# Scatter, gather and gate projections moved one tile later in a kernel of top-k attention, routed experts and a gated MLP

**Profiler page.** One profiled execution on the slowest core, in us unless ns is written; L12 is line 12 of the kernel. 1 busy time (PEld: TensorE's weight loads), 2 busy tenths in 40 slices (PEclk: granted clock), 3 DMA queues, 4 the chain that ended last, 5 costly groups with the idle time before them and its releaser, 6 DMA issues.

```text
span 1319.6 us, 32435 instructions
## 1 busy us (share of the span) xinstructions
PE 1162.7 (88%) x13156; PEld 987.3 (75%) x13156; DVE 884.3 (67%) x1851; ACT 566.8 (43%) x1152; POOL 666.4 (51%) x455
## 2 busy tenths in 40 slices
PE   5778885899689997999799997999899998879998
PEld 3455554787579986888589986787789977659987
DVE  8999999977697689877387689776678430022210
ACT  5677764555443345545343345454542221111112
POOL 5977775877563348666463348564852130010013
PEclk9888877899799988999999988999999999999999
DMA  3654427699434352999334352998333388954411
GB/s 119 251 184 144 135 90 277 214 390 389 138 133 158 127 212 91 366 346 345 118 134 161 128 208 89 336 349 288 97 113 129 128 307 308 389 173 158 171 59 33
DMA packets 127199, 263.46 MB, mean 200 GB/s; under 512 B 8823, under 2 KB 25591, under 8 KB 126784
## 3 DMA queue, kind: packets, MB, share of 16 engines
q1 hardware_dynamic: 118240, 245.42, 51.9%
q0 software_dynamic: 3520, 11.52, 2.6%
q10 hardware_dynamic: 5280, 4.33, 1.1%
HBM read 233.33 MB, written 31.07 MB: 200 GB/s over the span
## 4 chain that ended last, share of the span: by engine, by line
PE 60%; issue 13%; DVE 8%; POOL 7%; DMA 7%; ACT 3%; SPq 0%; ACTq 0%; POOLq 0%; DVEq 0%
PE pC L1264 7%; PE pA L1252 7%; PE psTU L1189 4%; PE psTU L1173 3%; DVE wk L944 3%; DMA e<-in_w 3%; PE psS L1164 3%; POOL sc L583 2%; PE pC L1315 2%; PE pD L1315 2%; DVE m L935 2%; PE pD L1316 2%; PE pC L1316 2%; PE pC L1317 2%; PE pD L1317 2%
## 5 line engine op out<-in xcount | busy, mean ns | idle before, releaser
L583 POOL TENSOR_SCALAR sc<-sc,m 128x576 f32<-128x576 f32 x144 | 248.9, 1729 | 238.2 <-DVE m L935 155.3
L935 DVE MAX8 m<-wk 128x8 f32<-128x576 f32 x432 | 310.2, 745 | 0.1
L944 DVE MATCH_REPLACE8 wk<-m,wk 128x576 f32<-128x576 f32 x288 | 213.8, 742 | 0.0
L585 POOL TENSOR_TENSOR ex<-sc,ex 128x576 f32<-128x576 f32 x144 | 204.4, 1419 | 12.0
L1173 PE MATMUL psTU<-cs,ex 128*128 128x128 f32 x720 | 114.5, 293 | 64.9 <-POOL ex L585 62.6
L1173 PEld LDWEIGHTS psTU<-cs,ex 128*128 128x128 f32 x720 | 91.7, 151 | 96.3 <-POOL ex L585 84.4
L935 DVE MAX8 m<-sc 128x8 f32<-128x576 f32 x144 | 108.5, 754 | 78.7 <-ACT sc L666 78.0
L615 POOL TENSOR_TENSOR al<-a,ah 128x512 fp32r<-128x512 f32 x48 | 62.5, 1305 | 189.6 <-ACT ah L790 189.6
L677 ACT ACTIVATE pT<-psTU 128x640 f32<-128x640 f32 x144 | 101.5, 705 | 118.3 <-PE psTU L1173 115.5
L666 ACT ACTIVATE sc<-psS 128x576 f32<-128x576 f32 x144 | 93.8, 651 | 127.3 <-POOL ex L585 91.7
L1189 PEld LDWEIGHTS psTU<-vb,pT 128*64 128x64 f32 x2560 | 93.8, 146 | 55.3 <-ACT pT L677 31.1
(11 more groups left out here) (167 smaller groups left out, 2553.4 us busy)
## 6 DMA issues: line engine op xcount, KB each, us to landing
e<-in_w SPq DMA_DIRECT2D x120, 1024.0 KB, 8.8
wh<-wh_scratch SPq DMA_DIRECT2D x48, 512.0 KB, 3.6
wl<-wl_scratch SPq DMA_DIRECT2D x48, 512.0 KB, 4.5
more<-in_w SPq DMA_DIRECT2D x12, 1024.0 KB, 15.0
rq<-in_qx SPq DMA_DIRECT2D x32, 320.0 KB, 4.1
rk<-in_kx SPq DMA_DIRECT2D x32, 288.0 KB, 4.1
wh_scratch<-wh SPq DMA_DIRECT2D x12, 512.0 KB, 2.7
wl_scratch<-wl SPq DMA_DIRECT2D x12, 512.0 KB, 4.2
```

Of the source, the lines that this page charges most:

```text
L583: nc.gpsimd.tensor_scalar(sc[n % SB][:, :], sc[n % SB][:, :], m8[n % SB][:, TOPK - 1:TOPK], None, ALU.is_ge).then_inc(mask_ready, 1)
L585: nc.gpsimd.tensor_tensor(ex[n % 2][:, 0:S], sc[n % SB][:, :], ex[n % 2][:, 0:S], ALU.mult).then_inc(probs_ready, 1)
L935: nc.vector.max(m8[n % SB][:, 8 * r:8 * r + 8], (wk[n % 2] if r else sc[n % SB])[:, :]).then_inc(done, 1)
L944: nc.vector.match_replace(out=wk[n % 2][:, :], in_to_replace=m8[n % SB][:, 8 * r:8 * r + 8], in_values=(wk[n % 2] if r else sc[n % SB])[:, ...
```

**Starting point.**

| what | us or share |
|---|---|
| median of three runs (lowest, highest) | 1317.67 (1313.78, 1318.63) |
| the profiled execution, its own time | 1321.41 |
| its span in the profile | 1319.6 |
| PE busy, of the span | 1162.7 (88%) |
| VectorE (DVE) busy | 884.3 (67%) |
| GpSimd (POOL) busy | 666.4 (51%) |
| ScalarE (ACT) busy | 566.8 (43%) |
| mean granted TensorE clock | 0.944 |
| PE in the chain that ended last | 60% |
| PE busy in 485 to 520 us (routing and scatter of the second chunk) | 27.98 of 35 |
| PE busy in 520 to 636 us (its experts) | 111.17 of 116 |
| PE busy in 636 to 675 us (late tile's end, gather, additions, x transposes) | 30.60 of 39 |
| PE busy in 675 to 782 us (its gate units) | 103.60 of 107 |
| VectorE busy in 485 to 520 us | 33.04 of 35 |
| DMA share in 240 to 340, 520 to 636, 818 to 930 us (experts) | 0.94, 0.91, 0.83 |

**Reference program.**

```python
def _attn_ref(q, k, v):                     # q, k, v: 4 batches, 8 heads, 576 tokens, 64
    scores = scale * np.matmul(q, k.transpose(0, 1, 3, 2))
    kth = np.partition(scores, -32, axis=-1)[..., -32:-31]
    scores = np.where(scores >= kth, scores, -1000000000.0)
    scores = scores - np.max(scores, axis=-1, keepdims=True)
    attn = np.exp(scores)
    attn = attn / (np.sum(attn, axis=-1, keepdims=True) + 1e-09)
    return np.matmul(attn, v)

def _moe_ref(x, w_skip, w_gate, w1, w2):    # 2304 tokens of 512, 8 experts of 512x1024 and 1024x512
    do_compute = x @ w_skip > 0
    out = x.copy()
    xc = x[do_compute]
    logits = xc @ w_gate
    e_idx = np.argmax(logits, axis=1)
    ...
    for e in range(E):
        mask = e_idx == e
        h = np.maximum(xc[mask] @ w1[e], 0.0)
        y[mask] = gate_w[mask, None] * (h @ w2[e])
    out[do_compute] = xc + y
    return out

def _moe2_ref(x, w_gate, w_val, w_out):     # 512 -> 1536 -> 512
    g = x @ w_gate
    silu = g * (1.0 / (1.0 + np.exp(-g)))
    return silu * (x @ w_val) @ w_out
```

**Change tried.** The scatter is issued behind the masks of tiles 4 and 5 (three tiles, then two) where it was behind those of 3 and 4 (two, then three). The gather moves from tiles 23 and 24 to 24 and 25, the additions, the transposes of `x` and the gate units each one tile later, and the 24 gate units are spread over seven tiles (4, 4, 4, 3, 3, 3, 3) where they had eight. One part of the down projection leaves the expert tiles and the rest is shifted; the last expert result is stored one tile earlier in the order of ScalarE. The first rounding of a token tile for the down projection waits for the gate units of its third instead of all 24. In the tail two of those roundings are issued between the last gate units, and two parts of the down projection go ahead of the late experts.

```diff
-W_ADD, W_X, W_GATE = W_LATE + 2, W_LATE + 3, W_LATE + 6
-DOWN_AT = ((2, 3, 4, 5, W_EXP + 4, W_EXP + 12, W_LATE, W_LATE + 1, W_LATE + 2, W_LATE + 3, W_LATE + 4, W_LATE + 5),
-           (2, 3, 4, 5, W_EXP + 2, W_EXP + 5, W_EXP + 8, W_EXP + 11, W_EXP + 14, W_LATE, W_LATE + 1, W_LATE + 2, W_LATE + 3, W_LATE + 4, W_LATE + 5))
+W_ADD, W_X, W_GATE = W_LATE + 3, W_LATE + 4, W_LATE + 7
+DOWN_AT = ((2, 3, 4, 5, W_EXP + 8, W_LATE, W_LATE + 1, W_LATE + 2, W_LATE + 3, W_LATE + 4, W_LATE + 5, W_LATE + 6),
+           (2, 3, 4, 5, W_EXP + 3, W_EXP + 7, W_EXP + 10, W_EXP + 13, W_LATE, W_LATE + 1, W_LATE + 2, W_LATE + 3, W_LATE + 4, W_LATE + 5, W_LATE + 6))
...
     g, n = w - W_GATE, WIN - W_GATE
-    first = UNITS - 2 * n
-    return range(2 * g + min(g, first), 2 * (g + 1) + min(g + 1, first)) if 0 <= g < n else range(0)
+    each, more = divmod(UNITS, n)
+    return range(each * g + min(g, more), each * (g + 1) + min(g + 1, more)) if 0 <= g < n else range(0)
...
-                if w == W_PLACE:
-                    scatter(m, range(0, 2))
                 if w == W_PLACE + 1:
-                    scatter(m, range(2, NT))
-                if w == W_LATE + 1:
+                    scatter(m, range(0, 3))
+                if w == W_PLACE + 2:
+                    scatter(m, range(3, NT))
+                if w == W_LATE + 2:
                     gather(m, range(0, 3))
-                if w == W_LATE + 2:
+                if w == W_LATE + 3:
                     gather(m, range(3, NT))
...
             def ahi(m, k):
...
-                if k == 0:
-                    act.wait_ge(a_ready, UNITS * (m + 1))
+                if t == 0:
+                    act.wait_ge(a_ready, UNITS * m + 2 * PF * (s + 1))
...
-                if W_EXP < w <= W_LATE and (w - 1 - W_EXP) % 2:
+                if W_EXP < w < W_LATE and (w - 1 - W_EXP) % 2:
                     j = (w - 1 - W_EXP) // 2
                     store_y(m, j, j % 2)
...
                         keep_y(m, j, j // 2, j % 2)
-                        if j % 2 and j + 1 < NE:
+                        if j + 1 == NE:
+                            store_y(m, j, j % 2)
+                        elif j % 2:
                             copy_tokens(m, j // 2 + 1)
...
                 for u in range(UNITS):
                     tanh_unit(m, u)
-                ahi(m, 0)
-                ahi(m, 1)
+                    if u >= UNITS - 4 and u % 2:
+                        ahi(m, (u - UNITS + 4) // 2)
...
                     if part == i:
                         gate_unit(m, u)
-                    if part == i + 1:
+                    if part == min(i + 1, 3):
                         value_unit(m, u)
...
             def down(m, k, fs, banks=(pD,)):
...
-                    if k == 0:
-                        pe.wait_ge(a_ready, UNITS * (m + 1))
                     pe.wait_ge(a_lo, n + 1)
...
             def tail():
...
+                tail_down(m - 1, 7, 8)
                 late_experts(m)
-                tail_down(m - 1, 7, 8, 9)
+                tail_down(m - 1, 9)
```

**Estimate beforehand.** TensorE was taken to bound most of the loop, with idle time around scatter and gather. 1317.7 - 7.3 (gather) - 2.8 (tail) + 3 (light tile) = 1310.6; with a little clock kept up, 1310 us, range 1300 to 1320.

**After the run.** Slower: a run takes 0.91% more time than it did.

| | before | changed |
|---|---|---|
| median, us (lowest to highest, five runs each) | 1317.67 (1313.78 to 1320.21) | 1328.77 (1326.62 to 1331.08) |
| ratio to before | 1 | 1.0091, 95% interval 1.0074 to 1.0109 |
| span of the profiled execution | 1319.6 | 1326.3 |
| TensorE busy, mean granted clock | 1162.7, 0.944 | 1166.5, 0.943 |

The change made the kernel 0.9% slower. (Two lines were added where the last expert result is stored, so from there on numbers are two higher, L1173 became L1175 and L1045 became L1047; in the down projection, L1330 to L1332, they are the same again.)

A forecast was written before the change was run, and what follows sets the result against it.

The forecast's parts named there:

- The step that failed: Around the gather: with mask 24 ahead, TensorE's 4.27 us wait goes in the second chunk, about 1.5 us in each other.
- a little clock kept up where the long stall goes: At the removed long stall: TensorE's clock stays up a little, taking the forecast from 1310.6 to 1310 us.
- The 1.5 us counted for the third chunk: At the third chunk's gather: a mask wait like the second chunk's, about 1.5 us, counted as part of the 7.3 us.
- The added tile between gather and gate units: Late tiles: one more light tile costs about 3 us in the first chunk; a down projection part fills it elsewhere.
- The scatter of the routed tokens one tile later: At the scatter: mask of tile 4 comes about 4.9 us earlier, but the gain is given back at tile 5; 0 counted.
- The tail: After the loop: the 2.8 us wait for the down projection's rounded operand goes, with two roundings between the gate units.
- the other move: In the tail: two down projection parts ahead of the late experts are worth nothing, since no late tile runs there.
- The way to slower: Tokens 3 us later per chunk, four gate units coupling TensorE to VectorE for 5 us; about 1324 us, chance of slower 0.16.

**Why the prediction was wrong.**

The prediction was 1310 us, 1300 to 1320; the kernel took 1328.8. The main cause of the loss is the later place of the gather, the five indirect DMAs by which GpSimd fetches the experts' results: with the gather alone put back one tile the changed kernel took 1317.1 us beside 1316.4 for the kernel before (ratio 0.9997, interval 0.9964 to 1.0030), against 1.0091 (1.0074 to 1.0109) for the full change. That is 0.94%, 12 us by the ratios and 10 us by the medians and by the traces.

**The step that failed: with mask 24 ahead of the gather TensorE's wait goes, 7.3 us in three chunks.** (A mask is GpSimd's compare and multiply of one tile, for which TensorE's transposes wait.) The wait did leave its tile, and GpSimd's work did not leave GpSimd. TensorE's waits for the mask around the gather were 4.6, 6.7 and 1.5 us in the three chunks before and 6.7, 6.6 and 5.9 us after.

The old place was cheap in two chunks, as GpSimd had to wait there anyway. In the first it is a wait for the exponential behind mask 23, 3.62 us in the changed kernel. In the third it is a wait for the rounding of a token tile behind mask 24. Before, three of the five gathers were issued ahead of that wait, and it took 0.95 us; in the changed kernel all five come behind it, and it took 7.79 us. The results then reached VectorE late, which stood 8.85 and 7.03 us for them in the third chunk (5.73 and 1.88 before). The second half of the gather now shares tile 25 with the next head's q and k, 3.4 us of GpSimd, and 10.3 us passed from tile 25 to 26 where it had been 7.8. TensorE, idle more often there, also ran slower: between the third chunk's tiles 23 and 27 its granted clock was 0.85 where it had been 1.00. The forecast counted on a little clock kept up where the long stall goes. In the second chunk it was kept up between tiles 23 and 25 (1.00 instead of 0.90) and lost between 25 and 27 (0.82 instead of 1.00).

Moving all five gathers out of tile 25 left the loss (ratio 1.0075, interval 1.0046 to 1.0105), and putting them ahead of the rounding, still in tiles 24 and 25, left most of it (1.0056, 1.0026 to 1.0086). So neither neighbour alone is the cause; it is the later tile. By the traces the neighbour that counts differs by chunk. In the first, all five gathers in tile 24 took back 2.4 of the 2.8 us that the gather's place costs in tiles 21 to 35; in the third, gathers ahead of the rounding took back 3.1 of 4.9. Both intervals overlap that of the full change, so how the cost divides is not settled.

Only the second chunk, with its late tile, had the stall of over 4 us that the move was to remove, and there the waits were 6.6 us where they had been 6.7. The 1.5 us counted for the third chunk stood at tile 26 and not behind the gather.

**The added tile between gather and gate units, 3 us in the first chunk and nothing in the others.** Near in the first chunk, and missed in the third. With gather, additions, transposes and gate units all at their old tiles the kernel took 1309.9 us (ratio 0.9952), 0.45% or 6 us less than with the gather alone back, though the intervals overlap. By the two traces, and with the moved down projection part (2.8 us) taken off, the late tiles cost 4.1 us in the first chunk, -1.6 in the second and 5.0 in the third. So the claim that a down projection part fills the tile held in the second chunk and failed in the third, where TensorE stood 2.1 and 1.1 us in front of such parts. How this splits between the added tile and shifted parts was not tried.

**The scatter of the routed tokens one tile later, with its gain given back where TensorE waits for them, 0 us.** This held, and for the reason given. TensorE's wait for mask 4 fell from 6.08 to 1.20 us in the second chunk, the one for mask 5 grew from 0.94 to 2.73, and 3.62 us of waiting for tokens appeared in front of their transposes. From tile 3 to tile 6 the three chunks took 1 us more in all; with the scatter alone put back the ratio was 1.0073, not told apart from 1.0091.

**The tail: 2.8 us for a rounded operand of the down projection, and nothing for moving two of its parts ahead of the late experts.** The sign was right, the reason half. The 2.8 us wait went. So did 2.1 of 2.58 us in which TensorE waited for a count, read it and branched past late tiles of which there were none, and 3.7 us at a granted clock of 0.55 behind it, which cost 1.6 us. That is what the other move was worth in the traces. The tail's changes alone in the kernel before gave a ratio of 0.9973 (0.9948 to 0.9998), 3.6 us, so the runs shut out neither 2.8 nor 6.5 us. The Trainium skill, "Advanced Engine Details and Errata", section "Control Flow Timing", puts a compare-and-branch at about 108 ns. The 2.58 us here also hold the wait for the count and its load, and no run took these apart, so the trace neither bears that figure out nor rules it out.

**The way to slower** that was named, late tokens and four gate units in a tile, was the wrong one. Four units cost TensorE nothing beyond themselves: third chunk tiles with four lasted 14.7 us, those with three 11.6 us before, and in the tail, with nothing between them, a unit lasts 3.2 us. The tokens did come late, but the shorter wait for the mask of tile 4 paid for that.

The sum by ratios: 0.94% for the gather, 0.45% for the rest of the late move, less 0.48% for what is left of the change, is 0.91%. It closes by the way it is made up, each term being the difference of two runs. Of the 0.48% the tail alone gave 0.27%. The remainder is scatter and the earlier store of the last expert result, for which the prediction had no term. With the late part back, the first chunk's late tiles were 3.7 us shorter than in the kernel before; that this is the earlier store was not shown by a run of its own.

**What to carry to other kernels.**

Suppose work is moved behind an instruction for which the busiest engine waits (here GpSimd's mask). First find the idle time that the old place was using. Read the issuing engine's own waits on both sides of the new place, and list what else its program has there: it is the sum over the next tiles that sets when the next such instruction comes. A move that is meant for one chunk with an exceptional tile is paid by all the others; count them chunk by chunk. A data-dependent branch that did nothing still cost TensorE a pause of 2.58 us in the tail, and 0.52 us with ready work in front of it.

**What the runs showed of the hardware.**

- A gather of 128 rows by indirect DMA held GpSimd for 0.94 to 1.06 us, three times of the forty in the two traces for 1.18 to 1.29, with 0.30 us to the next. Five of them occupied it for over 6 us, as long as two masks (1.7 and 1.4 us each).
- In the tail, the pause of 2.58 us behind a count and branch was followed by 3.7 us at a granted clock of 0.55. With work put ahead of the branch the pause was 0.52 us and the clock stayed at 1.00.
- Traces of kernels that are alike in a stretch differed there by more than some effects. From the second chunk's tile 35 to the third's tile 21 it was 161.2 and 156.2 us (the kernel before, and with the tail alone changed), and 157.1 to 160.0 us in four kernels with the changed loop. Tiles 21 to 35 repeated within 1.3 us in the first pair, and within 1.8 us with the scatter alone back.
